# Expert tiles: rows of the next tile and inner rows of this one turned together as 64-row blocks in two row groups

### Which function is being tuned?

```python
xn = x / (np.linalg.norm(x, axis=-1, keepdims=True) + 1e-06)
logits = xn @ en.T / tau                       # 2304 tokens, 8 experts
expert_idx = np.argmax(logits, axis=1)
...
for e in range(8):                             # w1[e]: 512 x 1024, w2[e]: 1024 x 512
    mask = expert_idx == e
    h = np.maximum(x[mask] @ w1[e], 0.0)
    out[mask] = gate_w[mask, None] * (h @ w2[e])
```

### What was edited?

The rows of tile t+1 and the inner rows of tile t are now turned in one stretch, after the 16 high down products of tile t-1 and before its 8 low ones. Each 128 by 128 transpose becomes two, one of rows 0 to 63 and one of rows 64 to 127, which lie in different row groups of the array and go to different banks of PSUM. ScalarE reads the two banks with a pattern that puts the 64-column blocks in order. Tiles 0 to 2 are turned as before, and the rows of tile 3 too.

```diff
+            def turn_x_by_rows(t):
+                pe.wait_ge(ld_x[t % 2], 16 * (t // 2 + 1))
+                pe.wait_ge(act_x, t)
+                for c in range(KC):
+                    last = turned_by_rows(ps_o, c, x[t % 2][:, c * P:(c + 1) * P])
+                last.then_inc(pe_x, 1)
+
+            def turned_by_rows(banks, c, src):
+                for h, r in enumerate((slice(0, HP), slice(HP, P))):
+                    last = pe.transpose(banks[:, h, c * HP:(c + 1) * HP], src[r, :], ident[r, r])
+                return last
...
+            def turn_h_by_rows(t):
+                pe.wait_ge(act_hh, HB * t)
+                pe.wait_ge(act_r, HB * (t + 1))
+                for c in range(FCE):
+                    last = turned_by_rows(ps_yy, c, hid[:, c * P:(c + 1) * P])
+                    if c % 4 == 3:
+                        last.then_inc(pe_hT, 1)
+
+            def turn_both(t):
+                if t + 1 < ST:
+                    turn_x_by_rows(t + 1)
+                turn_h_by_rows(t)
...
-                if t + 1 < ST:
+                if t == AHEAD:
                     turn_x(t + 1)
-                if t == AHEAD:
                     down_low(1, 0, 5, FCE)
-                if t > AHEAD:
-                    expert_down(t - 1, last_e, between=(lambda: turn_h(ST - 1)) if t == ST - 1 else None)
-                if t < ST - 1:
                     turn_h(t)
+                else:
+                    expert_down(t - 1, last_e, between=(lambda: turn_both(t)) if t < ST else None)
...
             def take_xT(t):
                 act.wait_ge(pe_x, t + 1)
-                act.copy(xeh, ps_x[:]).then_inc(act_xh2, 1)
+                if t > AHEAD + 1:
+                    src = ps_o[:, :, 0:KC * HP].rearrange("p h (c r) -> p h c r", r=HP)
+                    high, whole = by_rows(xeh), by_rows(xr)
+                else:
+                    src, high, whole = ps_x, xeh, xr
+                act.copy(high, src).then_inc(act_xh2, 1)
...
-                    act.wait_ge(pe_hT, HB * t + b + 1)
-                    act.copy(hh[t % 2][:, s], ps_hT[b][:])
+                    act.wait_ge(pe_hT, HB * (t + (t > AHEAD)) + (t <= AHEAD) * (b + 1))
+                    if t > AHEAD:
+                        src = ps_yy[:, :, b * 4 * HP:(b + 1) * 4 * HP].rearrange("p h (c r) -> p h c r", r=HP)
+                        high, whole = by_rows(hh[t % 2][:, s]), by_rows(hr[:, s])
...
-                if t == ST - 1:
+                if t < ST:
                     take_hT(t)
-                if t > AHEAD:
-                    take_rows(t - 1)
-                if t < ST - 1:
-                    take_hT(t)
-                if t == AHEAD:
-                    take_rows(t - 1)
+                take_rows(t - 1)
```

More of the change, by code:

```diff
@@ L1200, in take_yT, with by_rows @@
                 act.copy(yT[0], ps_yT[0][:]).then_inc(ev_yT[0], 1)
+            def by_rows(a):
+                return a.rearrange("p (c h r) -> p h c r", h=2, r=HP)
             def take_xT(t):
                 act.wait_ge(pe_x, t + 1)
-                act.copy(xeh, ps_x[:]).then_inc(act_xh2, 1)
+                if t > AHEAD + 1:
[4 more added lines that the diff above has]
+                act.copy(high, src).then_inc(act_xh2, 1)
                 act.copy(gates[:, t:t + 1], x[t % 2][:, DM:W])
-                act.copy(xr, ps_x[:]).then_inc(act_x, 1)
+                act.copy(whole, src).then_inc(act_x, 1)
             def root(n):
@@ L1291, in take_hT @@
                     s = slice(b * 512, (b + 1) * 512)
-                    act.wait_ge(pe_hT, HB * t + b + 1)
-                    act.copy(hh[t % 2][:, s], ps_hT[b][:])
+                    act.wait_ge(pe_hT, HB * (t + (t > AHEAD)) + (t <= AHEAD) * (b + 1))
+                    if t > AHEAD:
+                        src = ps_yy[:, :, b * 4 * HP:(b + 1) * 4 * HP].rearrange("p h (c r) -> p h c r", r=HP)
+                        high, whole = by_rows(hh[t % 2][:, s]), by_rows(hr[:, s])
+                    else:
+                        src, high, whole = ps_hT[b][:], hh[t % 2][:, s], hr[:, s]
+                    act.copy(high, src)
                     reach(act, pool_hl, HB * (t - 1) + b + 1)
-                    act.copy(hr[:, s], ps_hT[b][:]).then_inc(act_hh, 1)
+                    act.copy(whole, src).then_inc(act_hh, 1)
             relu(0)
```

### Where does the old version spend its time?

The page is one execution under the profiler, slowest core; times in us unless marked ns, Lnnn a source line. Parts: engine busy times, 40 slices in busy tenths (PEclk is TensorE's granted clock), DMA queues, the critical chain, the costliest instruction groups (busy, mean ns, idle before and its releaser), DMA issues.

```text
span 836.8 us, 18599 instructions
## 1 busy us (share of the span) xinstructions
PE 823.3 (98%) x6533; PEld 707.0 (84%) x6533; DVE 477.9 (57%) x1469; ACT 395.8 (47%) x1057; POOL 241.5 (29%) x261
## 2 busy tenths in 40 slices
PE   7999999999999999999999999999999999999996
PEld 6888888888888888888888888888888888888885
DVE  7765575665766656756565578776543445554000
ACT  5674555545455455554554337533434334343442
POOL 5992000000000000000000101386665656666432
PEclk9999999999999999999999999999999999999999
DMA  8764211102112111121100026575555444552100
GB/s 243 226 190 152 77 52 58 33 15 76 52 41 69 33 40 51 52 76 35 32 13 2 27 88 168 167 224 176 165 161 169 128 140 140 164 157 66 50 14 11
DMA packets 54427, 80.18 MB, mean 96 GB/s; under 512 B 11752, under 2 KB 28136, under 8 KB 54210
## 3 DMA queue, kind: packets, MB, share of 16 engines
q1 hardware_dynamic: 47986, 67.57, 26.6%
q0 software_dynamic: 4000, 11.29, 4.2%
q10 hardware_dynamic: 2352, 0.14, 0.3%
HBM read 69.51 MB, written 11.30 MB: 97 GB/s over the span
## 4 chain that ended last, share of the span: by engine, by line
PE 94%; DMA 2%; DVE 2%; issue 0%; ACT 0%; SPq 0%; POOL 0%; POOLq 0%; ACTq 0%; DVEq 0%
PE ps_h L852 24%; PE ps_y L869 22%; PE ps_h L1004 16%; PE ps_s L1033 15%; PE ps_out L797 4%; PE ps_s L755 3%; PE ps_y L1028 3%; PE ps_out L1033 1%; PE ps_out L956 1%; DMA y_scratch<-gate_tok 1%; PE ps_s L774 1%; DMA arena<-in_k 1%; PE ps_s L780 1%; PE ps_s L777 1%; DMA en_all<-y_scratch,gather_ids 0%
## 5 line engine op out<-in xcount | busy, mean ns | idle before, releaser
L852 PE MATMUL ps_h<-x_hi,win_hi 128*128 128x256 f32 x576 | 165.6, 295 | 0.1
L852 PE MATMUL ps_h<-x_lo,win_hi 128*128 128x256 f32 x576 | 158.5, 283 | 0.0
L852 PE MATMUL ps_h<-x_hi,win_lo 128*128 128x256 f32 x576 | 158.3, 283 | 0.0
L1160 ACT CAST gated_hi<-gated 128x256 fp32r<-128x256 f32 x144 | 58.5, 406 | 138.3 <-PE ps_y L869 98.4
L1428 DVE TENSOR_TENSOR gated_lo<-gated,gated_hi 128x256 fp32r<-128x256 f32 x144 | 64.6, 449 | 101.9 <-ACT gated_hi L1160 101.9
L852 PEld LDWEIGHTS ps_h<-x_hi,win_hi 128*128 128x128 f32 x576 | 107.8, 190 | 8.3 <-issue 2.7
L869 PE MATMUL ps_y<-wout_hi,gated_hi 128*128 128x512 f32 x288 | 114.1, 396 | 0.0
L869 PE MATMUL ps_y<-wout_hi,gated_lo 128*128 128x512 f32 x288 | 113.8, 395 | 0.0
L628 POOL MEMSET arena<- 128x64 bf16 x2 | 0.2, 151 | 390.8 <-DVE x_lo L1402 390.8
L869 PE MATMUL ps_y<-wout_lo,gated_hi 128*128 128x512 f32 x288 | 112.1, 389 | 0.0
L852 PEld LDWEIGHTS ps_h<-x_hi,win_lo 128*128 128x128 f32 x576 | 107.9, 191 | 2.3
(11 more groups left out here) (241 smaller groups left out, 1563.7 us busy)
## 6 DMA issues: line engine op xcount, KB each, us to landing
arena<-in_moe_w SPq DMA_DIRECT2D x64, 512.0 KB, 4.2
arena<-in_v SPq DMA_DIRECT2D x40, 128.0 KB, 3.2
y_scratch<-y_sb SPq DMA_DIRECT2D x9, 512.0 KB, 3.8
en_all<-in_moe_w_in SPq DMA_DIRECT2D x16, 256.0 KB, 3.9
arena<-in_v SPq DMA_DIRECT2D x16, 256.0 KB, 3.2
en_all<-in_moe_w_out SPq DMA_DIRECT2D x16, 256.0 KB, 3.9
arena<-in_q SPq DMA_DIRECT2D x31, 128.0 KB, 2.4
arena<-in_k SPq DMA_DIRECT2D x31, 128.0 KB, 2.9
```

Of the source, the lines that this page charges most:

```text
L852: last = pe.matmul(ps_h[m % 2][:, 0:TB], a[:, c, w], r[:, c, x], start=n == 0, stop=n == 3 * KC - 1)
L1160: act.copy(gh[m % 2][:], gate[:]).then_inc(act_gh, 1)
```

### How long did it take before?

| | |
|---|---|
| time, median of 3 runs | 839.72 us (838.03 to 843.18) |
| span of the profiled execution | 836.8 us |
| PE busy | 823.3 us (98%) |
| ACT busy | 395.8 us (47%) |
| POOL busy | 241.5 us (29%) |
| PE's share of the chain that ended last | 94% |
| granted clock (PEclk, tenths) | 9 in every slice |

### What happened to the run time?

Change in run time: -0.66%.

| | before | after |
|---|---|---|
| time, median of 11 runs each | 841.0 us (838.03 to 844.35) | 836.96 us (833.83 to 838.82) |
| ratio to before | | 0.9934, 95% interval 0.9919 to 0.9949 |
| span of the profiled execution | 836.8 us | 832.2 us |
| PE busy | 823.3 us (98%) | 817.5 us (98%) |
| ACT busy | 395.8 us | 396.7 us |

The ratio is 0.66% in the kernel's favour, some 5.5 us of 841. The two medians lie only 4.0 us apart, but single runs of either kernel scatter over 5 to 6 us, and the traces, whose rounds repeat to some 0.02 us, bear out the larger figure: 22 rounds of 0.25 us less give 5.5 us; the spans differ by 4.6 us only, because the profiled execution after had come to the loop 0.9 us later, before anything that the change touches.

What follows compares the result with a forecast made beforehand. TensorE was taken to bound the expert loop. Per round, 0.50 us from cheaper transposes plus 0.08 us for one stretch less, minus 0.10 us for row groups, leaves 0.48 us; 22 rounds save 10.6 us, giving 829 us, range 823 to 838.

Steps and rivals of the forecast that it cites:

- over 1% had been called the likeliest: Chances for the whole kernel: faster by over 1% 0.64, within 1% 0.29, slower by over 1% 0.07.
- TensorE bounds the loop, so whatever the transposes take is paid in full, and nothing takes it back elsewhere: Loop of the expert tiles: matmuls follow without idle time, transposes take 1.15 us a round, ScalarE and GpSimd have room.
- The two row groups work at the same time: Transposes in the expert loop: the price of a 64-row block was said to depend on the two groups working together.
- A block costs 27 ns, as the attention's 64 by 64 blocks do: New transposes in the expert loop: 27 ns each, taken from 24 attention blocks in 0.65 us; 24 make 0.65 us.
- Going in and out of the row groups costs 0.10 us: Ends of the merged stretch in each round: 0.10 us given back from the saving.
- Leaving a stretch of transposes costs 0.08 us, so one stretch less saves as much: First product behind a stretch: followed after 0.31 us, later ones after 0.23; one stretch out of two saves 0.08 us.
- the 0.36 and 0.79 us to the next start: Old transposes in one round: four of the rows 0.36 us, eight of the inner rows 0.79 us, together 1.15 us.
- The saving of a round: Each round from tile 3 on: 0.50 us plus 0.08 us, less 0.10 us, leaves 0.48 us; 10.6 us over 22 rounds.
- The strongest way to the other side: Blocks in the stretch do not overlap: 24 at some 60 ns, 1.44 us, a round 0.3 us longer, 846 us in all.

### Why was the prediction right in direction and wrong in size?

It said 829 us, 10.6 us less, with a range from 823 to 838. Faster was right, and the main cause as well, but the gain was about half of that: 0.66%, or 5.5 us, where over 1% had been called the likeliest. The median of 836.96 us lies near the slow end of the range.

Below, a block is one 64-row transpose, a whole one the 128 by 128 transpose of before, and a stretch the transposes that stand together between two products. The cost of a stretch is what the round would be shorter by without it: the time from the start of the last product ahead of it to the start of the second product behind it, less two product spacings of 227 ns.

**The main cause of the measured gain** is that two 64-row blocks in different row groups are turned at the same time, 62 ns for the pair, where a whole 128 by 128 transpose had 109 ns: 12 pairs make 0.74 us a round where 12 whole ones cost 1.33 us. **Of the 0.59 us, 0.35 us were given back** at the two ends of the stretch. Moving to one stretch, with whole transposes, took only 0.04 us off a round (837.99 us, ratio to before 0.9991, interval up to 1.0).

Point by point:

- *TensorE bounds the loop, so whatever the transposes take is paid in full, and nothing takes it back elsewhere.* Right. TensorE had no idle time in the loop after; a round went from 12.27 to 12.02 us, and 22 such rounds are the measured difference. ScalarE's copies from two banks took 587 to 622 ns, as from one.
- *The two row groups work at the same time.* Right. With the same blocks in runs of twelve of one row group, which leave little to overlap, the kernel took 845.12 us, 0.7% more than before the change. In runs of four and eight it took 840.71 us, 0.17% more.
- *A block costs 27 ns, as the attention's 64 by 64 blocks do.* Nearly: 31 ns, or 0.09 us a round for the 24 blocks. That it came so close is in part luck. The 0.65 us of the attention's 24 blocks is the length of a row, with the last block's way through the array; to the start of the next product it is 0.58 us (201.44 to 202.02), 24 ns each. Only 8 of the 24 have 128 moving columns, the other 16 have 64. And they load 64 columns of weights in four parts of the array, where here each block loads 128.
- *Going in and out of the row groups costs 0.10 us.* **This is the step that failed**, with the 0.08 us that the prediction took for the end of any stretch of transposes: together 0.18 us for the one stretch, measured 0.35 us. The 0.10 us had been read from no row. The costs of stretches of 8, 16 and 24 blocks, 0.59, 0.84 and 1.09 us, lie on a line with 0.34 us at zero blocks. With the same blocks at the two old places, where that is paid twice, a round took 12.37 us and the kernel 841.34 us, slower than before (ratio 1.0028). Without the merging, then, the change would have lost.
- *Leaving a stretch of transposes costs 0.08 us, so one stretch less saves as much.* Wrong. The first product behind a stretch of whole transposes is followed 0.31 us later, but it had started 28 ns behind the last transpose, which itself needs 109 ns: the 0.08 us are the part of that transpose's own time that the 0.36 and 0.79 us to the next start leave out. As part of the old price they belong there (1.15 + 0.16 = 1.31 us, measured 1.33); as a saving they do not, since the transposes stay. Whole transposes cost 110 to 112 ns each and their ends next to nothing. One stretch with all 12 of them saved 0.04 us a round.

In sum, the forecast for the stretch was 0.65 + 0.10 + 0.08 = 0.83 us and it took 1.09 us: 0.09 us from the blocks and 0.17 us from the ends. The saving of a round was put at 0.48 us and was 0.25 us.

The cost of the ends could have been read from the trace of before. In the attention a product started at 200.58 us and the first 64-column block at 200.89, 0.31 us later, where products follow each other after 0.23; ahead of whole transposes there was no such gap. PE's timeline of the kernel before:

```profile
200.34 0.39 PE L869 MATMUL ps_y<-wout_hi,gated_lo 128*128 128x512 f32 x1
200.58 0.39 PE L869 MATMUL ps_y<-wout_lo,gated_hi 128*128 128x512 f32 x1
200.89 0.73 PE L797 MATMUL ps_out<-arena 128*64 128x64 f32 x16
201.44 0.65 PE L755 MATMUL ps_s<-arena 64*64 64x128 f32 x24
202.02 0.39 PE L852 MATMUL ps_h<-x_hi,win_hi 128*128 128x256 f32 x1
```

The prediction took the block's price from there and not the gap beside it. *The strongest way to the other side*, blocks one after another at 60 ns, had the right price for a block alone (62 ns), but the overlap held.

The Trainium skill, "TensorEngine Tiling (Array Packing)", Key Properties, has both halves of this: parts of the array load weights and multiply in parallel, and a change of tiling mode drains TensorE. The traces agree with the first, at 62 ns for two blocks. With the second they agree in that the way in and out costs some 0.34 us; no run shows what TensorE does in that time.

What stays open is what the 0.34 us are made of. The trace shows 0.09 us ahead of the first pair, a first pair that is followed after some 111 ns and not 62, and about 0.2 us behind the last; no run here took these apart. Open too is whether the row groups alone let the blocks overlap: in every kernel here the two groups also write to different banks of PSUM, and no run gave them the same bank.

### What carries over to other kernels?

Price a change of the array's shape as a fixed cost and a cost per block: here 0.34 us for a stretch and 31 ns for each 64-row transpose against 55 ns for half of a whole one, so that a stretch pays from about 14 blocks (7 whole transposes) on, and two short ones that each pay it can lose what one long one gains. Alternate the row groups in the program: runs of 4 still overlapped fully, runs of 8 took 0.30 us more for 16 blocks. And in a stream of matmuls, read a group's cost from the start before it to the second start behind it, less two spacings: the first start behind a group can overlap the group's last member.

### What did the runs show of the hardware?

- A block of 64 rows and 128 weight columns starts every 62 ns in its row group, both where the other group works beside it (the change) and in the runs of eight and twelve where it does not. With 64 moving columns that is more than half of a whole transpose's 109 ns, so halves would be slower than wholes without the overlap.
- The weight load of 64 rows by 128 columns takes 138 ns by its row, that of 128 by 128 took 141 ns in the kernel before (`L1028`, median): the number of rows does not shorten it. The Trainium skill, "TensorE: Matmul & The Clock Gate", LDWEIGHTS (loading the stationary operand), says the same of the rows, and that the columns set the time. By the rows of the kernel before, half the columns shortened it little: 135 ns for 64 by 64 in the attention.

```profile
L1028 PEld LDWEIGHTS ps_y<-ident,en_all x200: 138/141/143, 527.8 to 822.5; 128*128 128x128 f32 x100
L755 PEld LDWEIGHTS ps_s<-arena 64*64 64x64 f32 x704 | 18.5, 135 | 0.4
```

- Matmuls in different row groups start out of program order by a few places: in the run with twelve and twelve, the first block of the second group began ahead of the last three of the first group. The Trainium skill, "TensorE: Matmul & The Clock Gate", The mechanism, says that matmuls start and end strictly in program order. The recorded starts here differ, and so does the time: in strict order only the two blocks where the groups meet could run together, 23 slots of 62 ns, and about 21 were used.
- Behind a stretch of transposes the products start some 231 ns apart for a while (224 to 236), and 227 ns after a longer stream of products; why was not tried.
